# Moving the middle tile's split and the second layer's output products within a pipelined two-MLP kernel

### What does this kernel compute?

```python
# mix: w = softmax(weight_gen); out[s] = sum over k of w[s, k] * x[s + k - 6]
def _moe_ref(x, w_in, w_out):                 # first layer
    h = x @ w_in
    g = h - np.tanh(h)
    return g @ w_out

def _moe2_ref(x, w_in, w_out, a, b):          # second layer
    h = x @ w_in
    h2 = h * h
    h3 = h2 * h
    P = a[0] + a[1] * h + a[2] * h2 + a[3] * h3
    Q = 1.0 + np.abs(b[0]) * np.abs(h) + np.abs(b[1]) * h2
    g = P / (Q + 1e-06)
    return g @ w_out
```

### Which lines change?

On ScalarE `middle_high` moves from chunk 2 to chunk 1 of the first stretch of half 0, ahead of the cast of chunk 0. On VectorE `middle_low` and `middle_tail_low` move from chunks 3 and 4 to chunks 1 and 2, and the last `corrected` of a half goes behind the first subtraction of the next. On TensorE each `down2_chunk` of the second stretch goes from behind the group `up(1, c)` to ahead of the next one, behind the `down1_chunk` that stands there; the last two stand around the last group, and the last `down1_chunk` goes ahead of that group.

```diff
# ScalarE
+                        if half == 0 and has2(n - 1) and not last(n) and cc == 1:
+                            middle_high(n)
                         if has1(n) and 1 <= cc and (cc < HALF or not has2(n - 1)):
                             first_high(n, half, cc - 1)
...
-                        if half == 0 and has2(n - 1) and not last(n) and cc == 2:
-                            middle_high(n)
# TensorE
                             if 2 <= cc < HALF - 2:
                                 mlp1_down(n, half, cc + 1)
+                            if cc == HALF - 1:
+                                mlp1_down(n, half, cc)
+                        if has2(n - 1) and not last(n) and cc > LAG2:
+                            down2_chunk(n - 1, c - LAG2 - 1)
                         if has2(n - 1):
...
                             up(1, c, hid[:, cc % 2, :], hid2_ready)
-                        if has1(n) and cc == HALF - 1:
-                            mlp1_down(n, half, cc)
...
-                        if has2(n - 1) and (cc >= LAG2 or last(n) and half == 1):
+                        if last(n) and (cc >= LAG2 or half == 1) or has2(n - 1) and cc == HALF - 1 and not last(n):
                             down2_chunk(n - 1, c - LAG2)
# VectorE
-                            for late in (left_c - 2, left_c - 1):
-                                quotient(left, late)
-                                scaled(left, late)
-                                corrected(left, late)
+                            quotient(left, left_c - 2)
+                            scaled(left, left_c - 2)
+                            corrected(left, left_c - 2)
+                            quotient(left, left_c - 1)
+                            scaled(left, left_c - 1)
                         if has1(n):
...
                                                     ALU.subtract).then_inc(g1_ready, 1)
+                        if has2(left) and cc == 0 and not (last(n) and half == 1):
+                            corrected(left, left_c - 1)
                         if half == 0 and has2(n - 1) and not last(n):
-                            if cc == 3:
+                            if cc == 1:
                                 middle_low(n)
-                            if cc == 4:
+                            if cc == 2:
                                 middle_tail_low(n)
```

### What did one profiled run look like?

One profiled execution on the slowest core, in us unless ns is written; L12 is line 12 of the kernel. 1 busy time (PEld: TensorE's weight loads), 2 busy tenths in 40 slices (PEclk: granted clock), 3 DMA queues, 4 the chain that ended last, 5 costly groups with the idle time before them and its releaser, 6 DMA issues.

```text
span 1373.6 us, 20481 instructions
## 1 busy us (share of the span) xinstructions
PE 1289.2 (94%) x6016; PEld 1061.0 (77%) x6016; DVE 1170.0 (85%) x1765; ACT 1202.0 (88%) x1938; POOL 984.9 (72%) x717
## 2 busy tenths in 40 slices
PE   0989999999999999999999999999999999999976
PEld 0668878788877878878788887878788787887865
DVE  6968888888898888888888898888888888888798
ACT  2478999898999898999898899998899898999987
POOL 6597788767778777788777769776778877744533
PEclk9999999999999999999999999999999999999999
DMA  8300010000000100010000000000010000000000
GB/s 201 109 1 33 1 39 6 11 32 11 32 0 11 32 11 32 0 43 0 11 32 11 32 0 13 31 11 32 0 43 0 11 32 12 1 1 12 1 12 12
DMA packets 12256, 31.57 MB, mean 23 GB/s; under 512 B 1220, under 2 KB 7490, under 8 KB 11712
## 3 DMA queue, kind: packets, MB, share of 16 engines
q1 hardware_dynamic: 11936, 31.19, 7.4%
q10 hardware_dynamic: 288, 0.00, 0.0%
HBM read 24.89 MB, written 6.29 MB: 23 GB/s over the span
## 4 chain that ended last, share of the span: by engine, by line
PE 30%; DVE 22%; issue 20%; POOL 13%; ACT 11%; DMA 1%; DVEq 0%; POOLq 0%; ACTq 0%; SPq 0%
PE acc L431 9%; POOL g_lo L269 5%; DVE work L552 4%; DVE work L565 3%; POOL mix_sum L175 3%; POOL prod L187 3%; DVE hid L559 3%; PE hid L404 3%; PE hid L405 3%; PE hid L408 3%; PE hid L407 3%; PE hid L406 3%; DVE work L642 2%; DVE g L600 2%; DVE work L638 2%
## 5 line engine op out<-in xcount | busy, mean ns | idle before, releaser
L269 POOL TENSOR_TENSOR g_lo<-g,g_hi 128x512 fp32r<-128x512 f32 x256 | 331.5, 1320 | 210.8 <-ACT g_hi L314 208.8
L284 POOL TENSOR_TENSOR work<-work 128x512 f32<-128x512 f32 x256 | 331.6, 1295 | 155.4 <-ACT work L366 151.9
L431 PE MATMUL acc<-down,work 128*128 128x192 f32 x2048 | 389.2, 333 | 32.7 <-DVE work L565 30.2
L431 PEld LDWEIGHTS acc<-down,work 128*128 128x128 f32 x2048 | 336.7, 190 | 93.3 <-DVE work L565 65.6
L404 PE MATMUL hid<-in_hi,up_hi 128*128 128x512 f32 x512 | 233.0, 455 | 11.9 <-DVE in_tail L503 5.2
L600 DVE TENSOR_TENSOR g<-hid,g 128x512 f32<-128x512 f32 x256 | 171.5, 687 | 81.5 <-ACT g L340 80.6
L638 DVE TENSOR_TENSOR work<-work,hid 128x512 f32<-128x512 f32 x256 | 174.7, 682 | 65.6 <-ACT work L362 65.1
L314 ACT CAST g_hi<-g 128x512 fp32r<-128x512 f32 x256 | 157.8, 617 | 79.9 <-DVE g L600 79.9
L366 ACT ACTIVATE work<-work,slope 128x512 f32<-128x512 f32 x256 | 208.0, 812 | 0.0
L405 PE MATMUL hid<-in_lo,up_hi 128*128 128x512 f32 x512 | 204.4, 399 | 0.0
L406 PE MATMUL hid<-in_hi,up_lo 128*128 128x512 f32 x512 | 203.7, 398 | 0.0
(11 more groups left out here) (74 smaller groups left out, 2070.8 us busy)
## 6 DMA issues: line engine op xcount, KB each, us to landing
x_rows<-in_x SPq DMA_DIRECT2D x14, 960.0 KB
out<-res SPq DMA_DIRECT2D x16, 384.0 KB, 2.3
work<-in_moe_w_in SPq DMA_DIRECT2D x2, 1024.0 KB, 10.1
work<-in_moe_w_in SPq DMA_DIRECT2D x4, 512.0 KB, 12.9
taps<-in_weight_gen SPq DMA_DIRECT2D x16, 112.0 KB, 2.0
work<-in_moe_w_out SPq DMA_DIRECT2D x1, 1536.0 KB, 22.5
down<-in_moe_w_out SPq DMA_DIRECT2D x1, 1536.0 KB, 9.4
x_rows<-in_x SPq DMA_DIRECT2D x1, 768.0 KB
```

Source lines behind the costliest of these rows:

```text
L269: nc.gpsimd.tensor_tensor(g1_lo[:, cc, :], g1[:, cc % G_SLOTS, :], g1_hi[:, cc, :].bitcast(F32), ALU.subtract).then_inc(lo1_ready, 1)
L284: nc.gpsimd.tensor_tensor(quad[:, jj % W_SLOTS, :], quad[:, jj % W_SLOTS, :], lin[:, jj % A_SLOTS, :], ALU.mult).then_inc(q_ready, 1)
L431: mm = nc.tensor.matmul(acc2[:, t // 2, t % 2 * D:(t % 2 + 1) * D], acts[:, t * P:(t + 1) * P], down2[:, c, :], start=(c == 0 and t % 2 == ...
```

### What were the times without the change?

| | before |
|---|---|
| time, median of three | 1370.26 us (1370.14 to 1373.84) |
| profiled execution, time / span | 1375.4 us / 1373.6 us |
| TensorE busy (PE) | 1289.2 us, 94% |
| ScalarE busy (ACT) | 1202.0 us, 88% |
| VectorE busy (DVE) | 1170.0 us, 85% |
| GpSimd busy (POOL) | 984.9 us, 72% |
| granted TensorE clock, mean | 0.996 |

### What did the forecast say?

TensorE was taken to bound the kernel; only waits could go. Terms 0.4 + 0.6 + 0.15, about 1.15 us a period, made 17 us over 15 periods: forecast 1353 us, between 1343 and 1364 us.

### Faster or slower?

The edit saved 2.2% of the run time.

The changed kernel took 1343.05 us (median of 4, 1342.45 to 1344.17) against 1371.51 us of the kernel before on the same chip (1370.14 to 1373.84): a ratio of 0.9784, 95% interval 0.9768 to 0.9799, 28.5 us less. The profiled executions span 1341.3 and 1373.6 us.

A forecast was written before the change was run, and what follows sets the result against it.

The forecast's parts named there:

- the middle tile: TensorE before half 0's second stretch: its wait for VectorE's last low part should go whole, 0.40 us a period.
- the middle tile's two casts: On ScalarE: about 1.1 us of casts fit in 1.65 us idle; low parts end some 3 us earlier, later subtractions not delayed.
- the fourth output product's wait: TensorE, second layer, each half's second stretch: the 0.2 us wait is covered but expected back, its chain running at ScalarE's pace.
- half 0's first output product: TensorE, second layer, half 0's second stretch: its 0.61 us wait is covered by a first-layer output product; counted as 0.6 us.
- Half 1's first output products: TensorE, second layer, half 1's second stretch: gaps of about 0.1 us are covered; counted as 0.15 us a period.
- What comes back: TensorE, second layer: only the 0.2 us waits at each half's fourth output product were expected back, so not counted as gain.
- the corrected activation's place: VectorE: each half's last corrected activation now follows a 0.6 us subtraction; named only as part of the way to a slower time.
- The slower outcome: Late corrected activation and later eighth second-layer group each half: 0.5 us waits add 15 us against 6 kept; 1379 us; slower 0.05.

### Why was the prediction right in kind and wrong in size?

**What made the kernel faster.** TensorE bounds the loop and waits less for its operands. Counted from start to start of its groups it lost 4.07 us a period before and 1.74 us after, and the period fell from a mean of 81.90 us to 79.57. One instruction of VectorE blurs the shares of this: the tap subtraction, which takes the taps' maximum off ahead of the softmax's exponential, lasts 0.39 or about 1.56 us before. Where it lasts 0.39 us, the period was 81.36 us before, 80.13 with the middle move alone, 80.49 with TensorE's new order alone and 79.29 with both (the corrected activation still in its old place). So moving the middle tile's split brings 1.2 us a period and the order 0.9, and together 2.07, nearly their sum. The new place of the last corrected activation (the last step of the second layer's activation, on VectorE) does the rest: without it the kernel took 1349.76 us, with it 1343.05.

**Right: the engine, the places and the sign.** The prediction named TensorE's waits at the middle tile and at the second layer's first output products of each half as what would go, and they went. It held that the middle tile's two casts fit ScalarE's idle time without pushing the later work back: the cast behind them, before which ScalarE had idled for 1.65 us, now follows them almost at once, and with the middle tile's move alone ScalarE started the second stretch of half 0 about 1.2 us sooner.

**Right: the fourth output product's wait comes back.** The prediction expected that the 0.2 us wait at the second layer's fourth output product, though covered now by a first-layer product ahead of it, would return two products later, since the chain of its operands runs at ScalarE's pace. With the last first-layer product put back behind the eighth group, so that the fourth product has no cover, the kernel took 1342.92 us, the same as with it. The loss is at the fourth product or at the sixth, and covering it brought nothing. That ScalarE sets the pace of that chain is argued, not shown: no run made ScalarE's work there shorter.

**Wrong: the size, 1.15 us a period where the profiled executions differ by 2.33.** The sum was 0.40 us at the middle tile, 0.6 at half 0's first output product and 0.15 in half 1, each priced by listed waits of one period; 17 us were forecast for the kernel, and 28.5 came. These terms were mis-sized.

- *The middle tile, counted as the listed 0.40 us.* It lost 0.81 us, as the starts of the groups show (1.73, 1.32 and 1.27 us instead of 1.17 each). The listed wait begins at a recorded end that lies about 0.16 us behind the point where the next matmul could start, and the two groups behind the wait ran 0.25 us slow. Alone, the move took 1.2 us off a period, because ScalarE also began the second stretch of half 0 sooner and the first two output products there lost 0.57 instead of 0.97 us. That second effect was not in the sum at all.
- *Half 0's first output product, counted as the listed 0.6 us.* It and the second one lost 0.97 us, for the same reasons as at the middle tile.
- *Half 1's first output products, counted as 0.15 us for gaps of about 0.1 us.* That fits the first product only in the periods in which the tap subtraction took 0.39 us (0.11 us lost). In 8 of the 13 periods of the profiled execution it took about 1.56 us, and the product then waited about 0.9 us. The list of waits had shown it: its longest entry was 0.9 us, longer than the 0.61 us that the sum took for the largest. The mean loss at that half's first two products was 0.98 us.
- *What comes back, counted as nothing beyond the fourth product's own wait.* The sixth products lose 1.33 us a period after against 0.31 before, and the third of half 1 loses 0.41 us, which the sum did not have. This error went the other way. With the tap subtraction left out, the loss at the third product is gone, so that one is the subtraction's 1.07 us. In all, 3.76 us a period of old losses went (0.81 at the middle tile, 0.98 and 0.97 at the first two products, 0.95 at the fourth, 0.04 elsewhere) and 1.43 us of new ones came (1.02 at the sixth, 0.41 at the third); the sum had 1.15 for the first three and nothing for the rest.

**Not foreseen: the corrected activation's place.** That the last corrected activation now follows a subtraction stood in the prediction only as a risk. It was worth 6.7 us. With the tap subtraction left out, the same step was worth 1.9 us (1337.75 against 1339.69 us). So it acts mainly by moving the work so that the tap subtraction always takes 1.07 us instead of mostly 1.55. No length of it was part of the forecast.

**The slower outcome** that the prediction named was new waits of 0.5 us in each half. Losses of that size came (0.70 and 0.63 us at the sixth products), but in place of old ones that were larger in sum.

### What carries over to other kernels?

On an engine that is always busy, measure what a wait costs from the starts of the work around it, against the same work undisturbed; here a listed 0.40 us stood for a loss of 0.81. Read several periods before pricing one, and if the longest entry of a list of waits is not in the period that was read, look for the period that has it. When work is put ahead of a late product as a cover, follow the same operand chain to the next product: here the cover at the fourth product paid nothing, while starting the chain sooner, through the middle move, paid more than its own wait.

### What did the hardware show that was not expected?

The subtraction of the taps' maximum, a 128x224 instruction of VectorE with both inputs in SBUF, took 0.39, 1.07 or 1.56 us with the same operands. In the loop it runs while GpSimd is computing low parts of about 1.3 us each. Three cases of the kernel before, GpSimd's instruction first: at the kernel's start with GpSimd idle, then a short and a long case of the loop.

```profile
7.45 0.39 DVE L510 TENSOR_TENSOR taps<-taps,tap_stat 128x224 f32<-128x224 f32 x1
...
704.60 1.55 POOL L269 TENSOR_TENSOR g_lo<-g,g_hi 128x512 fp32r<-128x512 f32 x1
704.60 0.39 DVE L510 TENSOR_TENSOR taps<-taps,tap_stat 128x224 f32<-128x224 f32 x1
...
785.90 1.31 POOL L269 TENSOR_TENSOR g_lo<-g,g_hi 128x512 fp32r<-128x512 f32 x1
785.89 1.56 DVE L510 TENSOR_TENSOR taps<-taps,tap_stat 128x224 f32<-128x224 f32 x1
```

Then after, where GpSimd has paused before it:

```profile
687.21 1.29 POOL L269 TENSOR_TENSOR g_lo<-g,g_hi 128x512 fp32r<-128x512 f32 x1 [0.26 <-ACT g_hi L314]
687.68 1.07 DVE L512 TENSOR_TENSOR taps<-taps,tap_stat 128x224 f32<-128x224 f32 x1
```

One of the two waits for the other. Where the subtraction is long, it ends about 0.25 us after the GpSimd instruction beside it (787.45 after 787.21, and 688.75 after 688.50), and that one takes its usual 1.3 us. Where it takes 0.39 us, as with GpSimd idle, the GpSimd instruction takes 1.55 us instead. The Trainium skill's "SBUF — State Buffer" (Who interferes with whom) says that a VectorE instruction with two SBUF inputs contends with a GpSimd instruction that reads SBUF, and that the port pair they share is an exclusive lock. The trace agrees: 1.56 beside 1.31 us, or 0.39 beside 1.55.

In all 13 periods of the kernel before, the two instructions begin within 0.03 us of each other, and in 8 of them it is the subtraction that waits. What decides this was not found. Where it waits, the period is 0.9 us longer, by its effect on the first output product of half 1.
